# Attention and feed-forward kernel: all transposes of a step in one place, the third bank in shifted halves

### Which function is being tuned?

```
# q, k, v: (4, 8, 1152, 64) float32; w_in: (512, 2048), w_out: (2048, 512)
q_pool = q.reshape(B, H, S // 2, 2, D).mean(axis=3)
scores = q_pool @ k.T / sqrt(D)
attn   = exp(scores - max(scores)); attn = attn / (sum(attn) + 1e-9)
x      = (attn @ v), heads side by side: (2304, 512)
h      = x @ w_in
out    = (h * tanh(log1p(exp(h)))) @ w_out     # all in float32
```

### What was edited?

`turn_halves` and `third_bank` become one function, `turn`, which issues every transpose of a step between the scores and the values. Upper and lower blocks alternate. The upper list takes its blocks of the third bank near its beginning, the lower list near its end. All waits of the step for free banks stand ahead of the first transpose; the wait for `upper_done` stands ahead of the lower half's first block in the third bank. Nothing of the third bank is left for the next step.

```
--- before.py
+++ after.py
@@ -531,57 +531,85 @@
                 if 0 <= step - 1 - LAG < N_TILES:
                     wait_kept(pe, step - 1 - LAG, 2)
 
-            def turn_halves(r):
-
-                pe.wait_ge(p_ready, r + 1)
-                for j in range(2):
-                    if r == 0:
-                        prep_read(pe, "queries", 2)
-                    else:
-                        wait_kept(pe, r - 1, j)
-                for t in range(TB):
-                    for j in range(2):
-                        rows = slice(j * HALF, (j + 1) * HALF)
-                        last = pe.transpose(ring[j][:, t * HALF:(t + 1) * HALF],
-                                            probs[r % N_P][rows, t * PART:(t + 1) * PART], ident[rows, rows])
-                        if t == TB - 1:
-                            last.then_inc(turned[j], 1)
-
-            def third_bank(step, half):
+            def turn(step):
+
 
 
                 kind, i = prep_of(step)
                 r = step - LAG
-                rows = slice(half * HALF, (half + 1) * HALF)
-                last = None
-                if not kind and not 0 <= r < N_TILES:
+                tile = 0 <= r < N_TILES
+                if not kind and not tile:
                     return
-                if half == 0:
-                    wait_third_bank(step)
+                p, j = divmod(i, 3)
+                operands = k_raw if kind == "keys" else q_sum
+                if kind and j == 0:
+                    if kind == "keys":
+                        pe.wait_ge(k_loaded, 128 * (p + 1))
+                    else:
+                        pe.wait_ge(q_summed, p + 1)
+                if tile:
+                    pe.wait_ge(p_ready, r + 1)
+                    for half in range(2):
+                        if r == 0:
+                            prep_read(pe, "queries", 2)
+                        else:
+                            wait_kept(pe, r - 1, half)
+                wait_third_bank(step)
+
+                def block(half, t):
+                    rows = slice(half * HALF, (half + 1) * HALF)
+                    return pe.transpose(ring[half][:, t * HALF:(t + 1) * HALF],
+                                        probs[r % N_P][rows, t * PART:(t + 1) * PART], ident[rows, rows])
+
+                def last_block(half):
+                    rows = slice(half * HALF, (half + 1) * HALF)
+                    return pe.transpose(ring[2][:, half * HALF:(half + 1) * HALF],
+                                        probs[r % N_P][rows, TB * PART:KB * PART], ident[rows, rows])
+
+                def operand(half, n):
+                    rows = slice(half * HALF, (half + 1) * HALF)
+                    c0 = (n + 1) * PART + half * HALF
+                    return pe.transpose(ring[2][:, c0:c0 + HALF], operands[rows, 3 * j + n].rearrange("p a d -> p (a d)"),
+                                        ident[rows, rows])
+
+                upper, lower = [0, 1, 2, 3, 4, 5, 6, 7], [0, 1, 2, 3, 4, 5, 6, 7]
+                if not tile:
+                    upper, lower = [9, 10, 11], [None, None, None, 9, 10, 11]
+                elif kind:
+                    upper, lower = [0, 8, 9, 10, 11, 1, 2, 3, 4, 5, 6, 7], lower + [9, 10, 11, 8]
                 else:
-                    pe.wait_ge(upper_done, 1 + sum(prep_of(n)[0] is not None or 0 <= n - LAG < N_TILES
-                                                   for n in range(step)))
-                if kind:
-                    p, j = divmod(i, 3)
-                    src = k_raw if kind == "keys" else q_sum
-                    if j == 0 and half == 0:
-                        if kind == "keys":
-                            pe.wait_ge(k_loaded, 128 * (p + 1))
+                    upper, lower = [0, 8, 1, 2, 3, 4, 5, 6, 7], lower + [8]
+                for n in range(len(lower)):
+                    if n < len(upper):
+                        t = upper[n]
+                        if t < TB:
+                            last = block(0, t)
+                        elif t == TB:
+                            last = last_block(0)
                         else:
-                            pe.wait_ge(q_summed, p + 1)
-                    for n in range(3):
-                        c0 = (n + 1) * PART + half * HALF
-                        last = pe.transpose(ring[2][:, c0:c0 + HALF], src[rows, 3 * j + n].rearrange("p a d -> p (a d)"),
-                                            ident[rows, rows])
-                    if half == 1:
+                            last = operand(0, t - KB)
+                        if t == TB - 1:
+                            last.then_inc(turned[0], 1)
+                        if t == (KB + 2 if kind else TB):
+                            last.then_inc(upper_done, 1)
+                    t = lower[n]
+                    if t is None:
+                        continue
+                    if t == (KB if kind else TB):
+                        pe.wait_ge(upper_done, 1 + sum(prep_of(m)[0] is not None or 0 <= m - LAG < N_TILES
+                                                       for m in range(step)))
+                    if t < TB:
+                        last = block(1, t)
+                    elif t == TB:
+                        last = last_block(1)
+                    else:
+                        last = operand(1, t - KB)
+                    if t == TB - 1:
+                        last.then_inc(turned[1], 1)
+                    if t == TB:
+                        last.then_inc(turned[2], 1)
+                    if t == KB + 2:
                         last.then_inc(kp_full if kind == "keys" else qp_full, 1)
-                if 0 <= r < N_TILES:
-                    last = pe.transpose(ring[2][:, half * HALF:(half + 1) * HALF],
-                                        probs[r % N_P][rows, TB * PART:KB * PART], ident[rows, rows])
-                    if half == 1:
-                        last.then_inc(turned[2], 1)
-                if half == 0:
-                    last.then_inc(upper_done, 1)
 
             def values(u, j):
 
@@ -654,13 +682,9 @@
                 turn_queries(i)
 
             for step in range(STEPS):
-                if step:
-                    third_bank(step - 1, 1)
                 if step < N_TILES:
                     scores(step)
-                if 0 <= step - LAG < N_TILES:
-                    turn_halves(step - LAG)
-                third_bank(step, 0)
+                turn(step)
                 for u, j in visits(step):
                     values(u, j)
                 if step in HIDDEN_AT:
```

### What did one profiled run look like?

The page is one execution under the profiler, slowest core; times in us unless marked ns, Lnnn a source line. Parts: engine busy times, 40 slices in busy tenths (PEclk is TensorE's granted clock), DMA queues, the critical chain, the costliest instruction groups (busy, mean ns, idle before and its releaser), DMA issues.

```text
span 882.4 us, 19307 instructions
## 1 busy us (share of the span) xinstructions
PE 860.6 (98%) x7406; PEld 650.4 (74%) x7406; DVE 452.1 (51%) x976; ACT 467.6 (53%) x1245; POOL 397.2 (45%) x484
## 2 busy tenths in 40 slices
PE   5999999999999999999999999999999999999998
PEld 3667766776676766666666688888888888888996
DVE  2777777787777777888784333311121112111210
ACT  3888888888888888888894421220012001200121
POOL 1889888898889888988885000000000000000000
PEclk9999999999999999999999999999999999999999
DMA  7812231323222231222010500010001000100011
GB/s 155 255 51 75 63 83 29 82 56 81 48 64 69 69 82 29 73 65 56 1 29 1 191 1 1 0 49 1 1 0 48 1 1 0 48 1 1 1 48 24
DMA packets 92315, 42.66 MB, mean 48 GB/s; under 512 B 77633, under 2 KB 83777, under 8 KB 92225
## 3 DMA queue, kind: packets, MB, share of 16 engines
q1 hardware_dynamic: 90576, 40.55, 17.1%
q10 hardware_dynamic: 1648, 0.89, 0.4%
HBM read 36.70 MB, written 4.72 MB: 47 GB/s over the span
## 4 chain that ended last, share of the span: by engine, by line
PE 85%; ACT 6%; POOL 3%; DVE 3%; issue 2%; DMA 0%; ACTq 0%; POOLq 0%
PE o_ps L598 15%; PE s_ps L518 13%; PE s_ps L622 8%; PE s_ps L623 7%; PE s_ps L624 7%; PE ring L545 6%; PE ring L644 5%; PE ring L643 5%; PE ring L645 5%; PE ring L574 3%; ACT probs L694 3%; POOL probs L464 3%; PE ring L579 2%; DVE neg_max L807 2%; PE o_ps L643 2%; PE o_ps L644 2%
## 5 line engine op out<-in xcount | busy, mean ns | idle before, releaser
L464 POOL TENSOR_TENSOR probs<-probs,factor 128x1152 f32<-128x1152 f32 x144 | 303.4, 2107 | 11.3
L807 DVE TENSOR_REDUCE neg_max<-s_ps 128x1 f32<-128x576 f32 x288 | 205.3, 752 | 95.5 <-PE s_ps L518 93.8
L694 ACT ACTIVATE probs<-s_ps,neg_max 128x576 f32<-128x576 f32 x288 | 211.3, 741 | 58.3 <-DVE neg_max L807 57.4
L518 PE MATMUL s_ps<-kT,qT 64*128 64x288 f32 (+1 forms) x1280 | 202.0, 432 | 4.0 <-ACT probs L694 3.4
L598 PE MATMUL o_ps<-pT,v 128*64 128x320 f32 (+1 forms) x1152 | 170.8, 418 | 0.4 <-ACT xT L716 0.4
L749 ACT ACTIVATE t_sb<-s_ps 128x1024 f32<-128x1024 f32 x36 | 36.9, 1026 | 252.9 <-PE s_ps L624 252.9
L858 DVE CAST g_hi<-t_sb 128x1024 fp32r<-128x1024 f32 x36 | 25.0, 694 | 264.0 <-PE ring L645 261.8
L710 ACT ACTIVATE pT<-ring 128x512 f32<-128x512 f32 (+1 forms) x288 | 127.3, 442 | 21.1 <-PE ring L579 20.3
L518 PEld LDWEIGHTS s_ps<-kT,qT 64*128 64x128 f32 (+1 forms) x1280 | 115.2, 180 | 26.9 <-ACT probs L694 14.2
L545 PEld LDWEIGHTS ring<-ident,probs 64*128 64x128 f32 x2304 | 108.5, 139 | 18.5 <-issue 14.8
L622 PE MATMUL s_ps<-x_hi,w_in_hi 128*128 128x512 f32 (+1 forms) x320 | 118.1, 369 | 0.6 <-ACT xT L719 0.6
(11 more groups left out here) (56 smaller groups left out, 942.3 us busy)
## 6 DMA issues: line engine op xcount, KB each, us to landing
v<-in_v_dram SPq DMA_DIRECT2D x32, 288.0 KB, 4.0
q_raw<-in_q_dram SPq DMA_DIRECT2D x15, 512.0 KB, 4.0
k_raw<-in_k_dram SPq DMA_DIRECT2D x62, 80.0 KB, 2.5
w_in_raw<-in_moe_w_in_dram SPq DMA_DIRECT2D x8, 512.0 KB, 8.4
w_out_raw<-in_moe_w_out_dram SPq DMA_DIRECT2D x8, 512.0 KB, 5.2
out_dram<-o_sb SPq DMA_DIRECT2D x16, 256.0 KB, 2.3
k_raw<-in_k_dram SPq DMA_DIRECT2D x62, 64.0 KB, 2.5
q_tail<-in_q_dram SPq DMA_DIRECT2D x30, 32.0 KB, 3.8
```

The source lines that it names most:

```text
L464: pool.tensor_tensor(pieces, pieces, by, ALU.mult).then_inc(p_ready, 1)
L518: last = pe.matmul(dst, qT[p % 2][rows, q_cols(g, n)], kT[p % 2][rows, k_cols(g, half, j)], start=True, stop=True)
L694: act.activation(probs[r % N_P][:].rearrange("p (a c) -> p a c", a=2)[:, :, j * PW:(j + 1) * PW], scores_of(j), ACT.Exp, bias=neg_max[:, r ...
L807: dve.reduce_max(neg_max[:, r % N_S, j:j + 1], scores_of(j), axis=AX.XY, negate=True).then_inc(max_done, 1)
```

### How fast was the old version?

| | before |
|---|---|
| median of three runs | 884.63 us (884.62 to 885.64) |
| profiled execution, its own time | 884.63 us |
| its span | 882.4 us |
| TensorE busy | 860.6 us (98%) |
| ScalarE busy | 467.6 us (53%) |
| VectorE busy | 452.1 us (51%) |
| GpSimd busy | 397.2 us (45%) |
| granted TensorE clock, mean | 0.997 of full speed |

### What happened to the run time?

The kernel now needs 2.2% more time.

The changed kernel takes 904.66 us (median of four runs, 904.09 to 905.02), against 884.62 us for the kernel before: a ratio of 1.0224, with a 95% interval of 1.021 to 1.0238. It is 20.0 us slower. The profiled execution took 904.71 us, its span is 902.5 us.

The account below looks back on a forecast made before the run. The prediction took TensorE to bound the attention stage: 884.6 + 8 (late wait for the third bank) + 3 (lower half's wait) - 3 (gains) = 892.6 us, stated as 892.5 us, range 883 to 902.

Parts of the forecast that it names:

- TensorE's own work: In the attention stage, TensorE bounds the time and issues the same transposes, scores and values as before.
- the pairing of halves: Pairing row halves in one place removes hardly any TensorE time, counted as nothing; the old order already overlapped them.
- The late wait: Turn's head waits for the third bank's copy: about 0.13 us per step with keys or queries, 90 steps, 8 us.
- alternation: A late turn gives the next ScalarE block slack, so about two thirds of the late-wait cost was taken: 8 us.
- The lower half's wait for the upper one inside the turn: Lower half waits only four pairs behind the upper: up to 0.1 us a step, partly hidden, say 3 us.
- The gains: Tail-tile scores lose four transposes ahead, last-but-one exponential gates scores less: about 0.2 us in 16 pairs, 3 us saved.
- The time given back because the scores end sooner: Without four lower transposes ahead, lower scores, then maximum, exponentials and copy, end about 0.24 us sooner.
- The way to the other side: ScalarE's whole block moves forward over 0.4 us, waits vanish, tail tiles' saving remains: 879 us; chance of faster 0.17.

### Why was the prediction wrong?

The prediction said slower by about 8 us (892.5 us, range 883 to 902). The direction held, the size did not: 904.66 us, 20.0 us slower.

**The main cause.** The changed kernel waits for the third bank at the head of each turn, where the kernel before waited at that bank's first transpose, about half a microsecond inside the turn. ScalarE empties the bank last, after two exponentials and two copies of probabilities, so the turn starts late: 1.58 us after the scores in place of 1.08 or 1.09 in two steps of nine, 1.83 in place of 1.47 behind the short visit of the values (the visit with one block in place of two or three). With this wait alone pulled ahead in the kernel before, and its order of transposes untouched, the kernel took 918.2 us in place of 884.7. With the third bank's waits called first in the code, so that the late one is released without delay, and ScalarE's copies of keys and queries cut to 16 of 384 columns, both in the changed kernel, it took 887.8 us in place of 904.7. The kernel before with the same short copies took 878.7 us, so 9.0 us of the loss were still there.

**TensorE's own work is unchanged and the pairing of halves saves nothing in an ordinary step: held.** The number of matmuls is the same, the stretch from scores to turn without a wait is 1.08 or 1.09 us in both kernels, and turn plus values take nearly the same. Two transposes on different row halves run beside each other: twelve pairs start within 343.24 to 344.03. The Trainium skill says so in "TensorEngine Tiling (Array Packing)", section Key Properties: different tiles of the array can load weights and multiply in parallel. The trace agrees, for both orders; the old one merely paired lower transposes with scores.

**The late wait: the mechanism held, its size failed.** I put the turn at the end of the copy and counted about 0.13 us for each step with keys or queries, two thirds of it for alternation, 8 us in all. The trace shows the alternation (1.12, 1.58, 1.12, 1.58), but the late turns of steps 2 and 4 are late by 0.50 us, the one behind the short visit by 0.75 us and that of step 8, where the scores of the tail tile (the last 64 query rows of both heads) are computed, by 0.15 us. Steps 7 and 9, which the prediction left out since no keys or queries lie in the bank there, are late by 0.12 and 0.24 us: they wait for the copy of the ninth block of probabilities. Against 1.08 us (1.13 for the tail tile) the turns of a pair start late by 2.3 us in sum; the bank's wait of about 0.4 us behind the short visit that was there before has to be taken off, so 1.9 us a pair, or 28 us in 15 pairs, where the prediction had 8.

Three things made this term too small. The first is the release, which the prediction put at nothing: the turn starts 0.25 us after the copy ends, not 0.06, since a transpose carries one wait itself, the others stand in wait instructions ahead of it, and the late one stood in the first of two. With the third bank's waits called first, and nothing else altered, the turn started 0.06 us after the copy and the kernel took 896.0 us, 8.6 us less. The second is that one step was taken for all: I read that the copy ended 0.37 us after the start of the turn, in the second step of a pair. In the kernel before, the copy ended 0.40, 0.54, 0.45 and 0.86 us after it in steps 2 to 5, only 0.07 us after it in step 6, and 0.24 us ahead of it in step 8, while steps 6 and 8 then have no wait at all. Less the 0.24 us given back, steps 2 to 5 leave 1.3 us a pair (an estimate from these numbers), where six times 0.13 us are 0.8. The third is steps 7 and 9. Even with the prompt release the turns of a pair start late by 1.7 us in sum, 1.3 us beyond the old wait, or 19 us in 15 pairs. That this run lies near my 892.5 us is luck: a gain that I had also counted too small stands against it (below). The Trainium skill, in "Perfetto Trace Analysis", section Identifying Dependency Chains, says that wait instructions may be put ahead of an instruction that waits on several engines; the built program here agrees, with two or three of them ahead of the turn.

**The lower half's wait for the upper one inside the turn, 3 us: about right, not isolated by a run.** Without the old wait of 0.40 us behind the short visit, turns and their third bank grow by 0.23 us a pair, 3.4 us in 15 pairs. The wait itself is in the trace: in the 86 turns with keys or queries whose records are complete, the lower half's first transpose into the third bank starts 0.044 to 0.054 us after the event of `upper_done`, and the one behind it 0.11 us later, where 0.06 is usual:

```profile
343.80 0.27 PE L572 MATMUL ring<-ident,k_raw 64*128 64x64 f32 x1
...
343.91 0.22 PE L572 MATMUL ring<-ident,k_raw 64*128 64x64 f32 x1
...
343.97 0.22 PE L572 MATMUL ring<-ident,k_raw 64*128 64x64 f32 x1
```

That is 0.05 us a turn, an estimate of 4 us for 90 turns. How much the three transposes add that used to hide beside the scores was not tried.

**The gains, 3 us: too small.** The scores of the tail tile no longer stand behind four transposes (0.39 us before, now none), and the scores behind the short visit no longer wait 0.39 us for an exponential; together 0.78 us a pair, 12 us. I had written 0.2 us a pair. Only the first half of this is a gain of the new order: with the early wait alone in the kernel before, the wait for the exponential was gone as well, presumably because the late turn of the step before gives ScalarE time. So both large terms were too small, and 28 + 3.4 - 12 comes to the measured 20. This sum is read off the same two traces that it explains; it shows that nothing large is missing, and is no test of its own.

**The time given back because the scores end sooner, 0.24 us a step: about right.** It shows when the wait stands at the head of the turn in both orders: the changed kernel then takes 904.7 us and the old order 918.2. Of these 13.6 us about 6 are the tail tile. In the rest, the turns of a pair start 0.87 us less late and are 0.52 us longer.

**The way to the other side did not come.** It supposed that ScalarE's whole block would move forward by more than 0.4 us. The block does start sooner by about 0.2 us after a step with keys or queries (1.62 us after the scores, before 1.83), close to the 0.24 us that the prediction counted; over 0.4 us did not happen.

### What carries over to other kernels?

When writes to a buffer are moved forward within a step, work out first when the buffer's reader is done, and compare that with the new time of need; a wait gathered at the head of a block takes the earliest deadline of all its buffers. Where several waits stand ahead of one instruction, see in the built program which one it carries, and let it be the one that arrives last (here: called first): 0.19 us each time, 8.6 us in this kernel. When a helper is made faster as a test, make it faster in the kernel before too: of the 10.4 us that shorter copies gave here, the kernel before gained 6.3 as well. An engine that is busy 98% of the span can still lose to a helper that is busy 86% of the stage, if a chain of that helper's work ends just where the first one waits.

### What did the runs show of the hardware that I had not expected?

From the end of a ScalarE copy to TensorE's first dependent transpose it took 0.06 us where the transpose itself carried the wait, 0.14 us where one wait instruction carried it (copy of probabilities ended at 343.10, turn at 343.24), and 0.25 us where another wait instruction followed. Counted from the semaphore event of the copy, the times are steadier than the records: 0.045 us in all 62 late turns of the kernel with the bank's waits called first, and in the changed kernel 0.135 us in all 25 late turns released through the last wait instruction and 0.24 or 0.25 us in 47 of 51 with another one behind it. So each wait instruction that TensorE's queue has still to pass after the late release costs about 0.1 us, although its own conditions have long been met. Where the late release comes early enough, it costs nothing: in the changed kernel the turn without a late bank starts 1.08 us after the scores, with the same wait instructions ahead of it.

A transpose that had to wait for a semaphore is followed by the next one on the same rows after 0.08 to 0.11 us and not 0.06. This is so at the head of a late turn (0.08 us behind wait instructions, 0.11 with the wait on the transpose), at `upper_done` (0.11), and in the kernel before at the third bank behind the short visit (0.11).
